# An expert's order computed earlier, and two weight pieces requested ahead of row loads

### Which function is being tuned?

```python
def reference(**kwargs):
    attn_out = _attn_ref(q, k, v)                    # 2 x 8 heads x 768 x 64, window 16 + block summaries
    x = attn_out.transpose(0, 2, 1, 3).reshape(1536, 512)
    x = _moe_ref(x, w_gate, w_noise, noise, w1, w2)
    return _moe2_ref(x, w_in, w_out, s, b)

def _moe_ref(x, w_gate, w_noise, noise, w1, w2):     # E = 8 experts, D = 512, F = 1024, top 2
    noisy = x @ w_gate + np.log1p(np.exp(x @ w_noise)) * noise
    top2 = np.argpartition(-noisy, 2, axis=1)[:, :2]
    top2_w = softmax of the two chosen logits
    out = np.zeros((N, D), dtype=np.float32)
    for e in range(E):
        for k in range(2):
            mask = top2[:, k] == e
            h = np.maximum(x[mask] @ w1[e], 0.0)
            out[mask] += top2_w[mask, k, None] * (h @ w2[e])
    return out

def _moe2_ref(x, w_in, w_out, s, b):                 # 1536 x 512 x 2048
    r = np.maximum(x @ w_in, 0.0)
    return (s * (r * r) + b) @ w_out
```

### What was edited?

The twelve VectorE operations up to `t_ord` are moved ahead of the early part's last VectorE steps (`split_first(6)` to `up_early(7)`) and raise `tables_ready` by themselves, so every later threshold of it is one higher. GpSimd reads the second expert's number and requests raw pieces 0 and 1 of slot 1 before it waits for the row load `xb_in[1]`; the other requests follow after that wait, in their old order.

```diff
--- before.py
+++ after.py
@@ -476,7 +476,7 @@
             sp.wait_ge(half_ready, 2)
             second = sp.value_load(t_half[0:1, 0:1], min_val=0, max_val=PART)
             load_part((0, 1), second, PART2)
-            sp.wait_ge(tables_ready, 1)
+            sp.wait_ge(tables_ready, 2)
             clear_head(1)
             for p in range(E - 1):
                 load_head(p + 1)
@@ -497,7 +497,7 @@
                 if p == 2:
                     sp.wait_ge(y_cleared, 48)
                 store_head(p)
-            sp.wait_ge(tables_ready, 2)
+            sp.wait_ge(tables_ready, 3)
             steps = overflow_steps(sp)
             sp.wait_ge(head.xb_turned, turns_before(E))
             sp.wait_ge(head.y_stored, 16 * tiles_before(E - 1))
@@ -551,9 +551,10 @@
                 pool.wait_ge(hi_in[k], 16 * p)
                 pool.tensor_tensor(piece(w_lo, slot, k), piece(w_raw, slot, k), piece(w_hi, slot, k).bitcast(F32), ALU.subtract).then_inc(pieces_split, 1)
 
-            def load_weights(p, e, slot, source):
+            def load_weights(p, e, slot, source, raw_there=0):
                 for k in range(PIECES):
-                    load_raw(e, slot, source, k)
+                    if k >= raw_there:
+                        load_raw(e, slot, source, k)
                     load_hi(e, slot, source, k)
 
             def split_weights(p, slot):
@@ -641,8 +642,10 @@
             pool.wait_ge(scores_done, NT)
             pool.wait_ge(tables_ready, 1)
             e = pool.value_load(t_ord[0:1, 1:2], min_val=0, max_val=E - 1)
+            for k in range(2):
+                load_raw(e, 1, w_source, k)
             pool.wait_ge(head.xb_in[1], 16)
-            load_weights(1, e, 1, w_source)
+            load_weights(1, e, 1, w_source, raw_there=2)
             pool.wait_ge(pieces_split, PIECES)
             split_weights(1, 1)
             with pool.Fori(1, LONG // 2 + 1) as i:
@@ -896,7 +899,7 @@
             first_head()
             for p in range(1, E - 1):
                 do_head(p)
-            act.wait_ge(tables_ready, 2)
+            act.wait_ge(tables_ready, 3)
             steps = overflow_steps(act)
             with act.If(steps >= 1):
                 with act.Fori(1, OVER + 1) as b:
@@ -1282,12 +1285,6 @@
             read_ranks(3)
             places(3)
             split_first(5)
-            split_first(6)
-            up_early(4)
-            up_early(5)
-            up_early(6)
-            split_first(7)
-            up_early(7)
             (cnt, key, after, base_e, order, more, room, steps, cumx, cumi, x_from, x_last, shift, base_p,
              over_e, over_x, over_l, over_y, kept) = (tb[:, i, :] for i in range(19))
             iota = cst[:, C_IOTA:C_IOTA + E]
@@ -1310,7 +1307,13 @@
             link(dve.tensor_tensor(ho, hot_p, bc(iota, E, 1), ALU.mult))
             dve.tensor_reduce(base_e, cg, AX.X, ALU.add)
             link(dve.tensor_reduce(order, ho, AX.X, ALU.add))
-            dve.tensor_copy(t_ord[:, :], order)
+            dve.tensor_copy(t_ord[:, :], order).then_inc(tables_ready, 1)
+            split_first(6)
+            up_early(4)
+            up_early(5)
+            up_early(6)
+            split_first(7)
+            up_early(7)
             dve.tensor_scalar(t_row[:, :], order, float(CAP), None, ALU.mult)
             link(dve.tensor_tensor(hb, hot_p, bc(base_e, E, 1), ALU.mult))
             link(dve.tensor_reduce(base_p, hb, AX.X, ALU.add))
@@ -1886,7 +1889,7 @@
             second_part()
             for p in range(1, E - 1):
                 if p == LONG:
-                    pe.wait_ge(tables_ready, 2)
+                    pe.wait_ge(tables_ready, 3)
                     steps = overflow_steps(pe)
                 do_head(p, p % 2 * SLOT, HEADS[p], HEADS[p + 1], turns_before(p + 1))
             with pe.If(steps >= 1):
```

### What did one profiled run look like?

One profiled execution on the slowest core, in us unless ns is written; L12 is line 12 of the kernel. 1 busy time (PEld: TensorE's weight loads), 2 busy tenths in 40 slices (PEclk: granted clock), 3 DMA queues, 4 the chain that ended last, 5 costly groups with the idle time before them and its releaser, 6 DMA issues.

```text
span 688.1 us, 10450 instructions
## 1 busy us (share of the span) xinstructions
PE 672.8 (98%) x4048; PEld 557.1 (81%) x4050; DVE 263.5 (38%) x574; ACT 213.3 (31%) x498; POOL 307.6 (45%) x278
## 2 busy tenths in 40 slices
PE   7999989999999999999999999999999999999998
PEld 3575778888788888888998888888888888888886
DVE  6676776241321214221121155843515235052230
ACT  3775863221221212122121213321324113151231
POOL 1635525768998385888899545102040020200000
PEclk9999989999999999999999999999999999999999
DMA  8998323799989393985969597902020020100001
GB/s 241 283 274 277 125 104 159 268 397 362 364 301 348 127 393 138 332 290 176 402 238 397 196 409 262 383 3 61 1 99 24 1 62 0 62 0 1 1 0 62
DMA packets 53129, 131.15 MB, mean 191 GB/s; under 512 B 6950, under 2 KB 8230, under 8 KB 53078
## 3 DMA queue, kind: packets, MB, share of 16 engines
q0 software_dynamic: 28080, 82.62, 33.8%
q1 hardware_dynamic: 24998, 47.83, 21.3%
HBM read 104.23 MB, written 25.41 MB: 188 GB/s over the span
## 4 chain that ended last, share of the span: by engine, by line
PE 90%; DMA 4%; SPq 2%; issue 1%; POOL 1%; ACT 1%; DVE 0%; ACTq 0%
PE ps L382 27%; PE ps L383 27%; PE ps L384 27%; DMA wg<-in_w_gate_dram 2%; PE ps L1694 2%; PE ps L1628 1%; PE ps L1553 1%; PE ps L1645 1%; SPq L345 1%; DMA xb<-x_sorted 1%; PE ps L1603 1%; POOL x_sorted L585 1%; DMA x_sorted<-x_sb,pos_i 1%; PE ps L1911 1%; PE ps L1548 1%
## 5 line engine op out<-in xcount | busy, mean ns | idle before, releaser
L552 POOL TENSOR_TENSOR w_lo<-w_raw,w_hi 128x1024 fp32r<-128x1024 f32 x56 | 134.4, 2415 | 20.1 <-DMA w_hi<-in_w_pieces_dram 18.4
L1051 DVE SCALAR_TENSOR_TENSOR h_lo<-ps,h_hi 128x192 fp32r<-128x192 f32 (+7 forms) x64 | 35.1, 548 | 192.7 <-ACT h_hi L745 192.7
L382 PE MATMUL ps<-w_hi,h_hi 128*128 128x512 f32 (+2 forms) x216 | 86.8, 402 | 0.0
L382 PE MATMUL ps<-x_hi,w_hi 128*128 128x192 f32 (+7 forms) x256 | 85.8, 335 | 0.0
L384 PE MATMUL ps<-x_hi,w_lo 128*128 128x192 f32 (+7 forms) x256 | 85.7, 335 | 0.0
L383 PE MATMUL ps<-x_lo,w_hi 128*128 128x192 f32 (+7 forms) x256 | 85.6, 334 | 0.0
L745 ACT ACTIVATE h_hi<-ps 128x192 fp32r<-128x192 f32 (+7 forms) x64 | 31.0, 484 | 175.5 <-PE ps L384 175.5
L384 PE MATMUL ps<-w_hi,h_lo 128*128 128x512 f32 (+2 forms) x216 | 84.7, 392 | 0.0
L383 PE MATMUL ps<-w_lo,h_hi 128*128 128x512 f32 (+2 forms) x216 | 84.6, 392 | 0.0
L1475 DVE SCALAR_TENSOR_TENSOR sqr<-relu,sbb 128x512 f32<-128x512 f32 x48 | 36.2, 754 | 113.0 <-ACT relu L916 112.2
L383 PE MATMUL ps<-y_lo,w_hi 128*128 128x512 f32 (+1 forms) x200 | 76.1, 381 | 0.0
(11 more groups left out here) (235 smaller groups left out, 1115.9 us busy)
## 6 DMA issues: line engine op xcount, KB each, us to landing
w_raw<-in_w_pieces_dram POOLq DMA_DIRECT2D x56, 512.0 KB, 14.4
w_hi<-in_w_pieces_dram POOLq DMA_DIRECT2D x56, 512.0 KB, 15.2
x_sorted<-zrow SPq DMA_DIRECT2D x7, 896.0 KB, 14.4
xb<-x_sorted SPq DMA_DIRECT2D x22, 256.0 KB, 7.1
y_sorted<-ysb SPq DMA_DIRECT2D x22, 256.0 KB, 2.0
w_raw<-in_w_pieces_dram SPq DMA_DIRECT2D x8, 512.0 KB, 6.4
w_hi<-in_w_in_dram POOLq DMA_DIRECT2D x8, 512.0 KB, 7.2
w_raw<-in_w_in_dram SPq DMA_DIRECT2D x8, 512.0 KB, 8.4
```

Source lines behind the costliest of these rows:

```text
L382: pe.matmul(acc, l_hi, r_hi, start=start, stop=False, skip_group_check=True)
L552: pool.tensor_tensor(piece(w_lo, slot, k), piece(w_raw, slot, k), piece(w_hi, slot, k).bitcast(F32), ALU.subtract).then_inc(pieces_split, 1)
L1051: dve.scalar_tensor_tensor(out=lo[:, at, i % FT, 0:rows], in0=ps[:, i % FT, 0:rows], scalar=0.0, in1=hi[:, at, i % FT, 0:rows].bitcast(F32 ...
```

### How fast was the old version?

| what | value |
|---|---|
| three runs | 689.41, 690.14, 696.7 us; median 690.14 us |
| span of the profiled execution | 688.1 us |
| TensorE matmul busy | 672.8 us (98%) |
| TensorE weight load busy | 557.1 us (81%) |
| VectorE busy | 263.5 us (38%) |
| ScalarE busy | 213.3 us (31%) |
| GpSimd busy | 307.6 us (45%) |
| moved by DMA | 131.15 MB, mean 191 GB/s |
| chain that ended last | PE 90%, DMA 4%, SyncE queue 2%, issue 1%, POOL 1% |

### What happened to the run time?

Change in run time: +0.79%.

| | before | with the change |
|---|---|---|
| median of 20 runs each | 689.32 us | 694.39 us |
| span of the profiled execution | 688.1 us | 694.4 us |
| TensorE matmul busy | 672.8 us | 675.2 us |
| start of the second expert's first matmul | 148.24 us | 154.76 us |

The ratio of after to before is 1.0079 (95% interval 1.0059 to 1.0099): 5.4 us slower. A few executions of either kernel ran in a slower state and are left out of this ratio; the two medians above alone would give 1.0074. The forecast was 690.7 us with a range to 693.0; the time lies above it.

The account below looks back on a forecast made before the run. TensorE was taken to bound the kernel; 690.1 us, less 0.1 gain, plus 0.1 for moved VectorE work and 0.6 for raw pieces beside the rows, gave 690.7 us, range 689.2 to 693.0.

Parts of the forecast that it names:

- the gain would end as slack: Second expert's pieces come 3 to 5 us earlier, but TensorE has no idle time to give back; gain 0 to 0.2 us.
- The price of the raw pieces beside the rows: Before the transposes, two 512 KB pieces moving beside the row load lengthen TensorE's wait by 0 to 1.5 us, likely 0.6.
- The forecast's unfavourable case: Pieces go wholly ahead of rows (3.2 us), next expert's row loads lose as much; about 696.5 us; over 1% slower: 0.03.
- The clock: TensorE between 122 and 148 us: busy throughout at a granted clock of 1.00; no cost entered for it.
- The cost of the moved VectorE work: VectorE's early hidden block split comes 2.5 us later; 0.3 us expected, mostly inside the 0.51 us wait; 0.1 us summed.

### Why the change made the kernel slower and the forecast missed it

**The main cause.** The change put two weight transfers of 512 KB ahead of a row load that TensorE was already waiting for. The row load, issued 2.7 us behind them, took 5.04 us from issue to landing in place of 2.42; TensorE's wait before it grew from 0.51 to 3.67 us, and behind a wait of that length TensorE came back at 1.2 GHz, half its clock, so the next stretch took 6.22 us in place of 3.85. Moving the order chain (the VectorE operations that compute which expert comes second) had also put a VectorE weight split beside one of the last scatters, which then took 1.99 us in place of 0.97 and delayed the row load by 1.0 us.

**The sum by the trace.** From the first of the last four scatters to the second expert's first matmul: +1.03 us (scatter), +2.62 us (row load), +2.37 us (clock), -0.13 us (a small wait ahead of the second expert that is gone), together 5.9 us; 5.4 us were timed. Each term was taken away in a run of its own. With the order chain behind the split the last three scatters took 0.97 us again. With the two raw pieces requested behind the rows, in place of ahead of them, the row load took 3.3 us and the loss fell from 0.79% to 0.39%; with the early order and no piece requested ahead at all it was the same 3.3 us and 0.41%. With the wait filled by matmuls that compute nothing the stretch took 3.85 us and the loss fell to 0.44%.

**That the gain would end as slack: right.** The forecast said that TensorE waits for the second expert's pieces by tenths only. With the change the fourth split piece is ready at 143.8 us and needed at 154.76, a lead of 11 us where it was 0.15. It came 4.3 us earlier than before (148.1 us), inside the 3 to 5 us of the forecast. Of the sixteen requests two came 7 us earlier, but the other fourteen waited for the delayed rows and came later (125.29 against 124.66).

**The price of the raw pieces beside the rows: this is the step of the forecast's sum that failed; its mechanism was right, its size wrong.** The forecast had the row load overlap perhaps a third of 3.2 us of transfer and gave it 0.6 us, at most 1.5. It was 2.6 us. With the early order the row load took 3.3, 4.1, 5.0 and 8.6 us behind none, one, two and four pieces. The first 0.9 us of the 2.6 came with the early order alone, the other 1.8 us with the two pieces. The forecast's unfavourable case (the pieces go wholly ahead, 3.2 us) was the near one.

**A second transfer beside the rows: overlooked.** The earlier order also makes the table earlier that SyncE's next transfer waits for, the clearing of the second expert's rows. It is issued 2.1 us behind the row load in place of 5.1, and once the pieces hold the rows up, the two move together: until the rows (0.39 MB) had landed, SyncE's queue had moved 0.78 MB. At the 410 GB/s that the windows reach in this stretch (120.28 to 120.78), the clear's 0.39 MB are by estimate about 1 us of the 5.04. It agrees that with the order chain behind the split, where the clear comes 3.1 us behind the rows and none of it moved before they landed, the same two pieces left the row load at 4.29 us. No run moved the clear alone, so how the 1.8 us divide between pieces and clear stays an estimate.

**How the queues share the engines.** With four pieces ahead SyncE's queue moved nothing for 3.3 us from the row load's issue while GpSimd's moved 1.04 MB; only then did both move (1.03 and 0.58 MB in 4.55 us), and the rows took 8.6 us. The Trainium skill, "DMA: Bandwidth & Descriptors", section "Queues, rings and completion order", says that each DMA engine takes turns between its queues, packet by packet. By that rule, with turns of equal size, the rows, on another queue than the pieces, would take at most about twice their own time however many pieces there are; this is an estimate from the page's rule. The trace does not agree (8.6 us against 3.3 with none ahead), and the measurement decides. Why the turns begin so late was not tried.

**The clock: a term the forecast put at nothing.** The forecast had seen a granted clock of 1.00 and took it as given. A wait on the path is not paid once: behind 3.67 us of idle time came 2.4 us more. In the profiled executions waits of 2.76, 3.67 and 7.23 us each brought the clock to half, those of 0.5 to 0.8 us did not, and of three near 1.9 us one did. The timed runs spread with the clock: of the 20 runs of the change the shortest, 689.87 us, had a mean granted clock of 0.995, and one of 698.97 us had 0.978. The kernel before spreads too (686.6 to 700.5 us), so this wait is not the only source of it.

**The cost of the moved VectorE work: looked for in the wrong place.** The forecast expected 0.3 us of waiting for the early hidden block, most of it inside the old 0.51 us, and so 0.1 us in the sum; the path lost 1.03 us. The wait it named is there (0.3 us). What it missed is GpSimd: a scatter that starts well inside a VectorE split ends 0.84 to 0.85 us behind the split's end. So it does eight times in the two traces; four of them: split to 114.95, scatter to 115.80 with the change; to 105.10 and 105.94, to 100.68 and 101.52 before, and to 111.39 and 112.23 with the change. A scatter that began 0.08 us ahead of a split (104.45 against 104.53 with the change) took its 0.97 us. The Trainium skill, "SBUF — State Buffer", section "Who interferes with whom", says that a VectorE instruction with two SBUF inputs contends with a GpSimd instruction that reads SBUF; the split has two such inputs and the scatter reads its row numbers there, and the trace agrees. The same section infers that such an instruction does not stall the DMA requests that GpSimd writes; for these scatters it did (1.99 us in place of 0.97), and the measurement decides. In the kernel before, the two splits ran back to back and the last three scatters stood clear of them.

**What stays open.** With nothing ahead of it, the part of the row load that TensorE waits for took 3.3 us in the two kernels with the order chain ahead of the split, and 2.4 to 2.7 us in six others: the kernel before, the two with the late order, and the three with SyncE's earlier read of the row number, of which two have the order early but behind the split. This 0.9 us was not traced to a cause. It is not the clear: in the kernel with the early order alone SyncE's queue moved only the rows' 0.39 MB until they had landed. By the timed runs the early order alone costs 2.8 us (interval 1.3 to 4.3), by its path 1.7 us.

### What carries over to other kernels?

Before a transfer is requested earlier, list every transfer that will be issued or in flight until the old time, and mark those that the busiest engine waits for: here the rows of the second part and, with the order late, the clearing of the next rows (12.6 us behind weights in place of 5.3). A transfer with slack belongs behind them. When a table is made earlier, ask which other transfers wait for it: here the clear moved up beside the rows. When a long two-input VectorE operation is moved, look at what GpSimd does at the new place; and price a new wait of about 2 us or more on TensorE with the stretch behind it at half clock as a case of its own (here it came in one of three executions at 1.9 us, and in each of three from 2.8 us on).

### What did the runs show of the hardware?

Behind one, two and four weight pieces of 512 KB requested 2.7 us earlier by GpSimd, rows requested by SyncE took 4.1, 5.0 and 8.6 us, and 3.3 us behind none; a part of a later clear on SyncE's queue moved with them. With four pieces ahead SyncE's queue moved nothing for its first 3.3 us. A scatter that GpSimd started inside a VectorE split of 1.22 us ended 0.85 us behind the split's end. A clear of 896 KB issued 0.8 us behind the first of sixteen weight requests landed after 12.6 us; one issued 0.9 us ahead of the first request landed after 5.3 to 5.8 us. TensorE's clock went to half behind idle times of 2.8, 3.7 and 7.2 us and, in one execution of three, of 1.9 us; with the change it was back at 2.4 GHz within 6 us of the work's return (1.00 from 131 us on, where work resumed at 124.95).
